# Feature copies ahead of row copies, the modality bias in single steps, and products of a cleared tile at the start

## The diff under test

Three things. ScalarE waits for and copies a unit's features before it waits for and copies the rows of the unit behind. The seven operations of the modality bias, before in one piece at the end of VectorE's unit 7, come one a unit in units 4 to 10. At the start VectorE clears a 128 x 128 tile, TensorE multiplies it by itself 12 times, and the scores of unit 0 come ahead of the mask products; with it the gate weights are loaded into a tile of their own, and GpSimd copies them to their place.

```diff
+    WARM = 12
+        warm = logits[:, :, :].rearrange("p e n -> p (e n)")[:, 0:P]
+        w_gate_t = fixed("w_gate_t", [P, KD, E])
+        s_clear = sem("s_clear")
# GpSimd
             for j in range(KD):
                 pool.tensor_copy(iw[:, j, 0:P], ident).then_inc(s_ident, 1)
+            pool.wait_ge(s_gatew, 16)
+            pool.tensor_copy(iw[:, :, P:XW], w_gate_t[:, :, :]).then_inc(s_ident, 1)
# ScalarE
-            act.dma_start(iw[:, :, P:XW], w_gate.rearrange("p (c e) -> p c e", c=KD)).then_inc(s_gatew, 16)
+            act.dma_start(w_gate_t[:, :, :], w_gate.rearrange("p (c e) -> p c e", c=KD)).then_inc(s_gatew, 16)
...
+                act.wait_ge(s_yTu, u + 1)
+                copy(xTu[:, u % 2, :, :], attn[:, :, 0:2 * P].rearrange("p r (m t) -> p r m t", m=2)).then_inc(s_xTu, 1)
                 if u:
                     keep(u - 1)
-                act.wait_ge(s_yTu, u + 1)
-                copy(xTu[:, u % 2, :, :], attn[:, :, 0:2 * P].rearrange("p r (m t) -> p r m t", m=2)).then_inc(s_xTu, 1)
# TensorE
+            def first_products():
+                pe.wait_ge(s_clear, 1)
+                for n in range(WARM):
+                    pe.matmul(bank[0][:, 0:P], warm, warm, start=True, stop=True)
...
-                    pe.wait_ge(s_gatew, 16)
-                    pe.wait_ge(s_ident, KD)
+                    pe.wait_ge(s_ident, KD + 1)
...
+            first_products()
+            scores(0, 0, 0, True)
             mask_products()
-            scores(0, 0, 0, True)
# VectorE
-            def biases():
-                dve.wait_ge(s_mod, 32)
-                link(dve.tensor_copy(modf[:, :], mod_i[:, :, 0:1].rearrange("p n a -> p (n a)")))
-                for m in range(NMOD):
+            def bias_step(n):
+                m = (n - 1) // 3
+                if n == 0:
+                    dve.wait_ge(s_mod, 32)
+                    link(dve.tensor_copy(modf[:, :], mod_i[:, :, 0:1].rearrange("p n a -> p (n a)")))
+                elif n % 3 == 1:
                     link(ts(modeq[:, :], modf[:, :], float(m), None, ALU.is_equal))
...
-                if u == 2 * B - 1:
-                    biases()
+                if B <= u <= B + 3 * NMOD:
+                    bias_step(u - B)
+            dve.memset(warm, 0.0).then_inc(s_clear, 1)
```

More of the change, by code:

```diff
@@ L980, in _ @@
             tt, ts = dve.tensor_tensor, dve.tensor_scalar
-            def biases():
-                dve.wait_ge(s_mod, 32)
-                link(dve.tensor_copy(modf[:, :], mod_i[:, :, 0:1].rearrange("p n a -> p (n a)")))
-                for m in range(NMOD):
+            def bias_step(n):
[4 more added lines that the diff above has]
+                elif n % 3 == 1:
                     link(ts(modeq[:, :], modf[:, :], float(m), None, ALU.is_equal))
-                    dst = bias if m == 0 else ta
-                    link(tt(dst[:, :, :], modeq[:, :].unsqueeze(1).to_broadcast([P, E, NT]),
+                elif n % 3 == 2:
+                    link(tt((ta if m else bias)[:, :, :], modeq[:, :].unsqueeze(1).to_broadcast([P, E, NT]),
                             mbias[:, m, :].unsqueeze(2).to_broadcast([P, E, NT]), ALU.mult))
-                    if m:
-                        link(tt(bias[:, :, :], bias[:, :, :], ta[:, :, :], ALU.add))
+                elif m:
+                    link(tt(bias[:, :, :], bias[:, :, :], ta[:, :, :], ALU.add))
             def lower(pair, raw, sm_):
```

## The computation

```python
def reference(q, k, v, moe, moe2):            # B 4, H 8, S 768, D 64
    for t in range(S):                        # decayed linear attention
        state = gamma * state + outer(k[:, :, t], v[:, :, t])
        y[:, :, t] = scale * einsum('bhd,bhde->bhe', q[:, :, t], state)
    x = y.transpose(0, 2, 1, 3).reshape(B * S, H * D)      # 3072 x 512
    logits = x @ w_gate + modality_bias[modality_id]       # 8 experts
    e_idx = argmax(logits)                                 # one expert for each token
    gate_w = softmax(logits)[e_idx]
    out[mask] = gate_w[mask] * (relu(x[mask] @ w1[e]) @ w2[e])   # for each expert e
    return (((out @ m1) * (out @ m2)) @ w3) @ w_out
```

## Baseline

| | us |
|---|---|
| median of 3 runs | 914.58 (912.18 to 915.71) |
| profiled execution | 913.23, span 911.5 |
| TensorE busy | 857.0 (94%) |
| VectorE, ScalarE, GpSimd busy | 289.2, 236.9, 91.7 |
| idle of TensorE before the score products (L770) | 23.4, of which 21.6 ended by ScalarE's feature copy, 19 times |
| TensorE busy in 46 to 66 us | 15.65 of 20.00 |
| transfers in 27 to 46, 46 to 66 us | 367, 319 GB/s |
| granted TensorE clock over the span | 0.99 |

### One profiled run, no edit

How to read it: one execution, slowest core, us unless ns; L and a number is a source line. 1 busy time by engine, 2 the same in 40 slices (tenths; PEclk the granted TensorE clock), 3 DMA queues, 4 the chain that set the end, 5 groups by cost and what they waited for, 6 DMA issues and landing times.

```text
span 911.5 us, 14723 instructions
## 1 busy us (share of the span) xinstructions
PE 857.0 (94%) x5828; PEld 738.9 (81%) x5829; DVE 289.2 (32%) x498; ACT 236.9 (26%) x388; POOL 91.7 (10%) x110
## 2 busy tenths in 40 slices
PE   7777789999879999999998999999999999999995
PEld 6777678788879998888888888888888888888884
DVE  3556659841212243111135332121121220230210
ACT  1223332431212243212135332122222221221210
POOL 2222100302020210202000000001001001001001
PEclk9999999999999999999999999999999999999998
DMA  8998763341130323311134202001002002001000
GB/s 276 365 315 283 239 244 115 99 171 57 47 93 1 92 107 103 109 49 36 56 138 139 92 1 70 24 0 70 23 0 81 12 0 92 0 0 47 0 9 38
DMA packets 43477, 84.14 MB, mean 92 GB/s; under 512 B 7729, under 2 KB 7857, under 8 KB 43441
## 3 DMA queue, kind: packets, MB, share of 16 engines
q1 hardware_dynamic: 33376, 60.08, 19.3%
q0 software_dynamic: 4736, 14.72, 5.2%
q10 hardware_dynamic: 5330, 8.86, 2.9%
HBM read 62.64 MB, written 21.00 MB: 92 GB/s over the span
## 4 chain that ended last, share of the span: by engine, by line
PE 89%; DVE 3%; ACT 3%; issue 3%; ACTq 0%; DMA 0%; POOL 0%; DVEq 0%
PE bank L393 45%; PE attn L393 32%; PE bank L770 3%; PE attn L798 3%; PE pair L783 2%; PE pair L874 1%; ACT x_keep L567 1%; ACT xTu L567 1%; PE attn L789 1%; PE bank L926 1%; DVE logits L1019 0%; DVE we_p L994 0%; PE pair L754 0%; DMA rank<-c_rank 0%; DVE w3T L994 0%
## 5 line engine op out<-in xcount | busy, mean ns | idle before, releaser
L393 PE MATMUL bank<-yT,wab 128*128 128x512 f32 x1152 | 262.2, 389 | 1.7 <-issue 1.7
L393 PEld LDWEIGHTS bank<-yT,wab 128*128 128x128 f32 x1152 | 216.1, 188 | 46.7 <-issue 1.9
L393 PE MATMUL bank<-xT,we_p 128*128 128x512 f32 (+2 forms) x768 | 153.6, 360 | 12.7 <-issue 8.9
L393 PEld LDWEIGHTS bank<-xT,we_p 128*128 128x128 f32 x768 | 136.2, 191 | 29.7 <-issue 11.3
L393 PE MATMUL attn<-hT,we_p 128*128 128x512 f32 (+2 forms) x768 | 153.6, 357 | 0.0
L393 PEld LDWEIGHTS attn<-hT,we_p 128*128 128x128 f32 x768 | 132.8, 188 | 14.6
L393 PE MATMUL attn<-wc,gT 128*128 128x512 f32 x576 | 131.5, 389 | 0.0
L393 PEld LDWEIGHTS attn<-wc,gT 128*128 128x128 f32 x576 | 108.1, 188 | 22.5
L1278 DVE TENSOR_TENSOR g<-bank,acopy 128x512 f32<-128x512 f32 x48 | 33.2, 692 | 258.8 <-PE bank L393 258.8
L1239 DVE SCALAR_TENSOR_TENSOR hT<-bank,hT 128x512 fp32r<-128x512 f32 x64 | 44.1, 691 | 171.9 <-ACT hT L641 171.9
L641 ACT ACTIVATE hT<-bank 128x512 fp32r<-128x512 f32 x64 | 38.2, 598 | 114.4 <-PE bank L393 114.4
(11 more groups left out here) (152 smaller groups left out, 580.0 us busy)
## 6 DMA issues: line engine op xcount, KB each, us to landing
we_raw<-in_moe_w_dram SPq DMA_DIRECT2D x6, 2048.0 KB, 9.3
yT_sorted<-yout ACTq DMA_DIRECT2D x8, 1024.0 KB, 4.8
qkv<-in_q_t_dram SPq DMA_DIRECT2D x24, 256.0 KB, 3.2
qkv<-in_v_dram SPq DMA_DIRECT2D x24, 256.0 KB, 4.9
x_rows<-x_keep SPq DMA_DIRECT2D x24, 256.0 KB, 5.1
ytile<-yT_sorted SPq DMA_DIRECT2D x6, 1024.0 KB, 5.1
qkv<-in_k_t_dram SPq DMA_DIRECT2D x23, 256.0 KB, 4.3
qkv<-in_k_dram SPq DMA_DIRECT2D x20, 256.0 KB, 5.1
```

The source lines that it names most:

```text
L393: i = pe.matmul(out_, left(a), right(b), start=(first and n == 0), stop=(last and n == 2), **kw)
```

## On the chip

Run time went down by 0.55%.

| | before | after |
|---|---|---|
| median of 6 runs, us | 914.07 (912.18 to 915.71) | 909.25 (906.24 to 910.27) |
| ratio | | 0.9945, 95% interval 0.9925 to 0.9964 |
| profiled execution, span, us | 913.23, 911.5 | 906.24, 904.5 |
| TensorE idle before the score products | 23.4 | 21.0 |
| of it from unit 4 on | 21.9 | 18.0 |

The change makes the kernel faster by 4.8 us in the medians. The two profiled executions are 7.0 us apart: 3.4 us of it lie in the attention stage and 3.6 between the first expert window and the closing stage, which the change does not touch. This second part is looked at under the experiments.

The account below looks back on a forecast made before the run. In units of about 5.0 us, TensorE's scores were taken to wait for ScalarE's feature copy, then VectorE's qdk. Gains of 3.4 + 1.0 + 0.2 = 4.6 us, rounded down to 4.4, gave 910.2 us, range 906.5 to 913.5.

Parts of the forecast that it names:

- Only a small part of the 21.6 us wait is won: Attention-stage scores: qdk replaces the feature copy as releaser, 0.19 us earlier; over 18 units 3.4 us.
- The last two units, 0.5 us each: Attention stage's last two units, without state product: qdk ends earlier than TensorE started; 1.0 us together.
- The bias costs nothing where it is put: VectorE: bias operations fit into the 1.1 us in which it waits for the next scores; nothing.
- The start is worth 0.2 us: Start: quicker TensorE pace worth up to 1.5 us, first masked product later by 1 us or more; 0.2 us won.
- The sum: Whole kernel: 3.4 + 1.0 + 0.2 = 4.6 us, rounded down to 4.4 for loop overhead that may not hide.
- The way to the slower side: Delayed mask costs 3 us at the start, transfers nearly full from 27 to 46 us take back unit gains; about 917 us.

## Looking back

### Why the forecast of 910.2 us held, and which step of it failed

The kernel went from 914.07 to 909.25 us, ratio 0.9945 (0.9925 to 0.9964). The main cause is that ScalarE's copy of a unit's features no longer stands behind the copy of the rows of the unit behind. With these two copies exchanged and nothing else the kernel took 910.79 us beside 914.5, ratio 0.9961 (0.9944 to 0.9978).

- **Only a small part of the 21.6 us wait is won.** Said: the scores also wait for VectorE's decayed queries, which end 0.19 us earlier than the feature copy, so 18 units win 3.4 us. The mechanism is right: the idle time before the scores from unit 4 on fell from 21.9 to only 18.0 us, its named releaser changed from ScalarE's feature copy (`xTu`) to VectorE's decayed queries (`qdk`), and four units in the middle of the stage took 19.35 us where they took 20.18, which is 0.21 us for each. The size, 3.57 us from the scores of unit 4 to those of unit 22, was met with some luck. 1.29 us of it lie in the first four units, where TensorE stops within its work in some executions and not in others: these four took 20.78 us before and 19.49 after, but 20.96 with the exchange alone and 19.75 with the new start alone. The 14 units behind them won 2.28 us (2.62 with the exchange alone). That the decayed queries are the next to wait for was shown by moving them: with the decayed queries ahead of the logits reduction a unit took 3.89 us and not 4.8 to 4.87, the stage ended 18.0 us earlier than with the change, and the kernel took 894.58 us.
- **The last two units, 0.5 us each.** Nearly right: 0.37 and 0.47 us. With the step above that is 4.41 us, where the two terms of the sum were 3.4 and 1.0.
- **The bias costs nothing where it is put.** Right, as far as the trace shows. The forecast put the time in which VectorE waits for the scores at 1.1 us. It is longer: from the end of `qdk` at 53.03 us to the next masking at 54.84 it is 1.81 us, and a step of 1.20 us fitted into it. This unit, with a step, took 4.81 us and others without one 4.80. (It is six operations, in six of the seven units; the section on the change says seven.)
- **The start is worth 0.2 us.** Failed in its mechanism, and in the two profiled executions in its sign too. The forecast took the quicker pace to be kept once it was reached, and the price to be a mask that comes 1 us late. In the trace the first masked product came at 10.03 us and not 10.42, earlier; but TensorE, done with its early work at 8.5 us, idled until 11.4, its granted clock fell to 0.50, and the scores of unit 1, the output of unit 0 and the scores of unit 2 ran at half the pace or little above it (1.98, 1.97 and 1.84 us for 1.10, 1.09 and 1.10). The kernel before had slow scores of unit 1 as well (1.99 us), but it was at the quick pace from 15.24 us on, and the new one only from about 17.6. So the scores of unit 1 came 0.39 us earlier than before and those of unit 3 1.03 us later. With products of the cleared tile put into that gap the clock stayed at 1.00, and the scores of unit 1 and the output of unit 0 took 1.10 and 1.09 us. The Trainium skill, "TensorE: Matmul & The Clock Gate", Part 1, has the slow clock as the default that activity lifts, and says that idle time brings it back; the traces agree.
- **How much the start costs is not settled.** It depends on when the clock comes back, and that differs between executions with the same start: behind the same start the clock was back by 14.6 us in the run with the decayed queries moved, where the scores of unit 3 started at 18.74 us, and only at about 17.6 us in the kernel with the change as it is, with 20.28. With the new start alone on the kernel before they started at 20.86. The old start gave 19.25 (the kernel before) and 19.67 (the exchange alone). The mean of the three (19.96) is 0.5 us later than that of the two (19.46), with a spread larger than that. The Trainium skill, "TensorE: Matmul & The Clock Gate", Part 1, calls the turning point variable from run to run, as seen here. Nor does a loss at the start reach the end in full: with the new start alone it was 1.61 us at unit 3 and 0.58 us at the end of the stage.
- **The sum.** 4.41 us from the units less 1.03 from the start is 3.38 us, the distance of the stage's ends; the median moved by 4.8 us, with 3.3 to 6.9 us by its interval. What lies between is within what the expert windows vary from one execution to the next (324.0 to 329.1 us in six traces), but was not measured apart. So the forecast of 4.4 us was met in part by luck: in these two executions the start was taken too well by 1.2 us, and no step of the forecast names what made up for it in the medians.
- **The way to the slower side** (3 us lost at the start, the transfers taking the rest) did not come: the start lost 1.03 us, and with the decayed queries moved the transfers followed units of 3.89 us, at 375 GB/s.

### What to carry to other kernels

When a wait is long, look up every operation that the same instruction waits for, and when each of them ends: what the removal of the last one wins is its distance to the second, here 0.19 us of 1.1, and not the wait. (Measured: 0.21 us a unit.) Then ask what it would take to move the second as well; here it was the order of three statements on VectorE, for 14.7 us. And look what follows early products that are to quicken the clock: here TensorE idled for 3 us behind them and the pace was lost again; with the gap filled it was kept.

### What the runs showed of the hardware

- In the kernel after, the granted clock fell to 0.50 about 2.4 us into an idle time of 3 us and stayed there until about 17.6 us, through 6.2 us of nearly full work (11.4 to 17.6 us). In the execution with the decayed queries moved, with the same start, it was back by 14.6 us. In the expert windows of the kernel before there was such a fall too: 5.1 us of idle time from 267.0 us, then

```profile
267.00:272.10 5.10, 0.02 (x1) 0.89 0.68 196
272.10:275.00 2.90, 2.86 (x9) 0.50 0.08 28
275.00:278.00 3.00, 3.00 (x12) 0.53 0.00 0
278.00:281.00 3.00, 3.00 (x19) 1.00 0.00 0
```

  and the 96 products of that window took 19.50 us where the next window's took 16.91.
- The granted clock that the profile prints at the start of an execution need not be the pace: in the kernel before, 32 score products took 1.99 us at 11.81 us and 1.10 at 15.80, both under 1.00. There only the durations tell the clock.
- Products of a cleared tile kept the clock up: with 20 of them in the gap it stayed at 1.00 up to 13.4 us. One of 128 x 128 x 128 in f32 costs 0.24 us at the quick pace (4.73 us for 20).
- A small operation of VectorE that started while GpSimd made a product of two tiles ended only behind that product. In the kernel after, the bias product of 128 x 192 took 1.20 us, where it took 0.36 in the kernel before with GpSimd idle; VectorE's ends 0.22 us behind GpSimd's here:

```profile
52.48 1.45 POOL L519 TENSOR_TENSOR kdk<-qkv,small 128x512 f32<-128x512 f32 x1 [3.36 <-PE bank L820]
52.95 1.20 DVE L1001 TENSOR_TENSOR ta<-modeq,mbias 128x192 f32<-128x192 f32 x1
```

  The Trainium skill, "SBUF — State Buffer", section "SBUF: two separate sides", tells of a pair of ports that GpSimd and an operation of VectorE with two inputs in SBUF (as this one) share, and that the first to start holds for its whole instruction. By that rule the second waits, and the trace agrees; it cost TensorE nothing in this unit, which took 4.81 us.
